# Q and K sorted into rows through DRAM by two whole transfers each, V as the standing operand of the state products, a tile of its own for each output store

## The edit

Q and K of a chunk are written whole to a DRAM tensor (one transfer each) and read back whole, in rows (one each), in place of six transfers each from partition to partition; the gains go the same way, earlier. q with k, and a_re with a_im, lie side by side in DRAM, so each pair is one load. In the state products V stands and K moves; the product comes out turned, so ScalarE copies it to SBUF and TensorE turns it back for VectorE. Each of the six output stores of a batch has its own tile (four of them the tiles of the angles). Banks 2 and 4 change roles. The gains' exponential moves from the end of stage 3 to the middle of stage 2.

```diff
-            def to_rows(rows, cols, landed):
-                for r in range(2):
-                    for i in range(G):
-                        at = r * HD + i * FINE
-                        sp.dma_start(rows[at:at + FINE, :, :], cols(r, i)).then_inc(landed.sem, 16)
-            def keys_across(b, c):
+            def sort_keys(b, c):
                 sp.wait_ge(s_K.sem, s_K.at(b, c + 1))
+                sp.dma_start(k_sorted[c].rearrange("(n p) t -> p n t", p=P),
+                             Kz[c % 2].rearrange("p r (i t) -> p (r i) t", i=G)).then_inc(s_k_out[c % 2].sem, 16)
...
+            def keys_back(b, c):
+                sp.wait_ge(s_k_out[c % 2].sem, s_k_out[c % 2].at(b, c // 2 + 1))
                 if c >= 2:
                     sp.wait_ge(s_score.sem, s_score.at(b, 2 * c - 2))
                 elif b:
                     region_free(b, c)
-                to_rows(KT[c % 2], lambda r, i: Kz[c % 2][:, r, i * P:(i + 1) * P], s_kt_in[c % 2])
+                sp.dma_start(KT[c % 2][0:2 * HD, :, :], k_sorted[c].rearrange("(n h) t -> n h t", h=H))\
+                    .then_inc(s_kt_in[c % 2].sem, 16)
...
                     if c >= 1:
-                        keys_across(b, c + 1)
+                        keys_back(b, c + 1)
+                        queries_back(b, c + 1)
                         if c + 2 < C:
                             load_v(b, c + 2)
-                        queries_across(b, c + 1)
+                    if c + 2 < C:
+                        sort_keys(b, c + 2)
+                        sort_queries(b, c + 2)
...
                     sp.wait_ge(s_mix.sem, s_mix.at(b, 2 * C))
+                    sort_keys(b_next, 0)
+                    sort_queries(b_next, 0)
                     load_qk(b_next, 1)
                     load_v(b_next, 2)
-                    keys_across(b_next, 0)
-                    queries_across(b_next, 0)
-                    gains_across(b_next)
+                    keys_back(b_next, 0)
+                    queries_back(b_next, 0)
                     load_qk(b_next, 2)
-                for n in range(2 * KD - 1):
+                for n in range(KD):
                     store(b, n)
                 if not last:
-                    keys_across(b_next, 1)
-                    queries_across(b_next, 1)
+                    sort_keys(b_next, 1)
+                    sort_queries(b_next, 1)
+                for n in range(KD, 2 * KD - 1):
+                    store(b, n)
+                if not last:
+                    keys_back(b_next, 1)
+                    queries_back(b_next, 1)
                 store(b, 2 * KD - 1)
...
             def keys_values(b, c):
...
                 for h in range(H):
-                    ins = mm(bank[4][0:2 * HD, h * HD:(h + 1) * HD], Kn[:, h, :, :], v_in[c % 3][:, h * HD:(h + 1) * HD])
+                    lo = 64 * (h % 2)
+                    ins = mm(bank[4][lo:lo + HD, 2 * HD * (h // 2):2 * HD * (h // 2 + 1)],
+                             v_in[c % 3][:, h * HD:(h + 1) * HD], Kn[:, h, :, :])
                 ins.then_inc(s_kv.sem, 1)
+            def turn_state(b, c):
+                pe.wait_ge(s_kv_sb.sem, s_kv_sb.at(b, c + 1))
+                if c >= 1:
+                    pe.wait_ge(s_sum.sem, s_sum.at(b, c))
+                for j in range(PAIRS):
+                    ins = t.transpose(heads(bank[2][0:2 * HD, :])[:, j, 0:112], KV[0:112, j, :], ident[0:112, 0:112])
+                ins.then_inc(s_kv_t.sem, 1)
...
             def finish(b, n):
                 dve.wait_ge(s_ch.sem, s_ch.at(b, n + 1))
-                if 2 * KD * b + n >= 2:
-                    dve.wait_ge(s_stored[n % 2].sem, s_stored[n % 2].at(b, n // 2))
-                d.scalar_tensor_tensor(out_sb[:, n % 2, :], channel_bank[n][:, 0:N2], 0.0, x_sb[:, n, :],
+                if b:
+                    dve.wait_ge(s_stored[n].sem, s_stored[n].at(b, 0))
+                d.scalar_tensor_tensor(out_tile[n], channel_bank[n][:, 0:N2], 0.0, x_sb[:, n, :],
                                        ALU.max, ALU.add).then_inc(s_out.sem, 1)
```

More of the change, by code:

```diff
@@ L27, in at, with token_mixer_program @@
         return b * (self.per_batch * self.unit) + (n + self.ahead) * self.unit
-def token_mixer_program(nc, q, k, v, a_re, a_im, U, V, w1, w2, w_tc, w_tok, out):
-    B, S, D = q.shape
+def token_mixer_program(nc, v, qk_rows, a_rows, U, V, w1, w2, w_tc, w_tok, out):
+    B, S, D = v.shape
     HD = 48
@@ L47, in token_mixer_program @@
     assert 2 * D == C * P
+    q_sorted = nc.dram_tensor("q_sorted", [C, 2 * G * P, P], F32)
+    k_sorted = nc.dram_tensor("k_sorted", [C, 2 * G * P, P], F32)
+    gain_sorted = nc.dram_tensor("gain_sorted", [2 * G * P, C - 1], F32)
     w_tok_split = nc.dram_tensor("w_tok_split", [2 * C, P, 2, S], F32)
@@ L77, in token_mixer_program @@
         minus_mid = sb("minus_mid", [P, G, C])
-        gain = sb("gain", [P, G, C - 1])
+        gain = sb("gain", [P, 2, G, C - 1])
         gain_rows = sb("gain_rows", [P, H, C - 1])
@@ L110, in token_mixer_program @@
         out_sb = sb("out_sb", [P, 2, N2])
+        out_tile = [out_sb[:, 0, :], out_sb[:, 1, :], tA[:, :], tB[:, :], tC[:, :], tD[:, :]]
         region_at = nc.sbuf_base
@@ L132, in token_mixer_program, with a_pair @@
         HALVES = 4 * C
+        def a_pair(b, c):
+            if b == 0:
+                return a_first[:, c - 1, :, :] if c else a_in[:, 3, :, :]
+            return a_in[:, c % A_BUFS, :, :]
         def a_part(b, c, j):
-            if b == 0:
-                return a_first[:, c - 1, j, :] if c else a_in[:, 3, j, :]
-            return a_in[:, c % A_BUFS, j, :]
+            return a_pair(b, c)[:, j, :]
         def decay_of(c, i):
@@ L155, in token_mixer_program @@
         score_bank = (bank[6], bank[7])
-        u_bank = [bank[i] for i in (4, 6, 7, 6, 7, 6)]
+        u_bank = [bank[i] for i in (2, 6, 7, 6, 7, 6)]
         theta_bank, rows_bank = bank[6], bank[7]
@@ L177, in token_mixer_program @@
         s_v3 = sem("s_v3", 0)
-        s_a_first = [sem(f"s_a_first{c}", 0, 32) for c in range(C)]
-        s_a_in = [sem(f"s_a_in{i}", 2 if i + A_BUFS < C else 1, 32) for i in range(A_BUFS)]
-        s_qk_in = [sem(f"s_qk_in{i}", C // 2, 32) for i in range(2)]
+        s_a_first = [sem(f"s_a_first{c}", 0, 16) for c in range(C)]
+        s_a_in = [sem(f"s_a_in{i}", 2 if i + A_BUFS < C else 1, 16) for i in range(A_BUFS)]
+        s_qk_in = [sem(f"s_qk_in{i}", C // 2, 16) for i in range(2)]
         s_v_in = [sem(f"s_v_in{i}", C // 3, 16) for i in range(3)]
-        s_qt_in = [sem(f"s_qt_in{i}", C // 2, 2 * G * 16) for i in range(2)]
-        s_kt_in = [sem(f"s_kt_in{i}", C // 2, 2 * G * 16) for i in range(2)]
-        s_gain_in = sem("s_gain_in", 1, 2 * G * 16)
+        s_q_out = [sem(f"s_q_out{i}", C // 2, 16) for i in range(2)]
+        s_k_out = [sem(f"s_k_out{i}", C // 2, 16) for i in range(2)]
+        s_qt_in = [sem(f"s_qt_in{i}", C // 2, 16) for i in range(2)]
+        s_kt_in = [sem(f"s_kt_in{i}", C // 2, 16) for i in range(2)]
+        s_gain_out = sem("s_gain_out", 1, 16)
+        s_gain_in = sem("s_gain_in", 1, 16)
         s_sq = sem("s_sq", C)
@@ L218, in token_mixer_program @@
         s_score_sb = sem("s_score_sb", 2 * C)
-        s_gain = sem("s_gain", 1)
+        s_gain = sem("s_gain", 2)
+        s_kv_sb = sem("s_kv_sb", C - 1)
+        s_kv_t = sem("s_kv_t", C - 1)
         s_sum = sem("s_sum", C - 1)
@@ L253, in token_mixer_program @@
         s_out = sem("s_out", 2 * KD)
-        s_stored = [sem(f"s_stored{i}", KD, 16) for i in range(2)]
+        s_stored = [sem(f"s_stored{i}", 1, 16) for i in range(2 * KD)]
         def piece(n):
@@ L280, in load_a @@
                 loaded = s_a_in[c % A_BUFS] if b else s_a_first[c]
-                for j, src in enumerate((a_re, a_im)):
-                    sp.dma_start(a_part(b, c, j), src[b, c * P:(c + 1) * P, :]).then_inc(loaded.sem, 16)
+                sp.dma_start(a_pair(b, c), a_rows[b, c * P:(c + 1) * P, :].rearrange("p (j d) -> p j d", j=2))\
+                    .then_inc(loaded.sem, 16)
             def load_qk(b, c):
@@ L288, in load_qk @@
                     sp.wait_ge(s_K.sem, s_K.at(b, c - 1))
-                for j, src in enumerate((q, k)):
-                    sp.dma_start(qk_in[c % 2][:, j, :], src[b, c * P:(c + 1) * P, :]).then_inc(s_qk_in[c % 2].sem, 16)
+                sp.dma_start(qk_in[c % 2], qk_rows[b, c * P:(c + 1) * P, :].rearrange("p (j d) -> p j d", j=2))\
+                    .then_inc(s_qk_in[c % 2].sem, 16)
             def load_v(b, c):
@@ L318, in queries_across @@
                     region_free(b, c)
-                to_rows(QT[c % 2], lambda r, i: Qz[c % 2][:, r, i * P:(i + 1) * P], s_qt_in[c % 2])
+                sp.dma_start(QT[c % 2][0:2 * HD, :, :], q_sorted[c].rearrange("(n h) t -> n h t", h=H))\
+                    .then_inc(s_qt_in[c % 2].sem, 16)
             def region_free(b, c):
@@ L326, in region_free, with sort_gains @@
```

(94 more changed lines are left out.)

20 lines of the change are left out of this document (12 added, 8 removed).

## The computation

```python
# stage 1: a decaying complex state per head, read out by q
scale = np.minimum(mag, 0.999) / (mag + 1e-06)
for t in range(S):
    new_re = ar * S_re - ai * S_im
    new_im = ar * S_im + ai * S_re
    kv = np.einsum('bhd,bhe->bhde', k[:, :, t], v[:, :, t])
    S_re, S_im = (new_re + kv, new_im)
    y[:, :, t] = np.einsum('bhd,bhde->bhe', q[:, :, t], S_re)
# stage 2: a rank-32 token mix and a channel MLP
u = x + ((xt @ U) @ V).transpose(0, 2, 1)
x = u + np.maximum(u @ w_ch1, 0.0) @ w_ch2
# stage 3: rotated token mix, then one channel layer
theta = x @ w_theta
u = x + einsum('ts,bsd->btd', w_tok_r, x * cos(theta)) + einsum('ts,bsd->btd', w_tok_i, x * sin(theta))
out = u + np.maximum(u @ w_ch, 0.0)
```

## The kernel as it stood

| | |
|---|---|
| time, median of 2 runs | 934.39 us (932.1 to 936.69) |
| the profiled execution's own time | 932.47 us |
| its span in the trace | 930.7 us |
| PE busy | 768.9 us (83%) |
| DVE, ACT, POOL busy | 492.0, 366.8, 254.6 us |
| mean granted TensorE clock | 0.922 |
| chain that ended last | PE 55%, SyncE's queue 19%, DVE 12%, issue 4%, ACT 4%, DMA 4% |
| of it, the issues of line 303 (Q, K and gains to rows) | 16% |

### Profiler output for the unedited kernel

One profiled execution on the slowest core, in us unless ns is written; L12 is line 12 of the kernel. 1 busy time (PEld: TensorE's weight loads), 2 busy tenths in 40 slices (PEclk: granted clock), 3 DMA queues, 4 the chain that ended last, 5 costly groups with the idle time before them and its releaser, 6 DMA issues.

```text
span 930.7 us, 13253 instructions
## 1 busy us (share of the span) xinstructions
PE 768.9 (83%) x4864; PEld 737.2 (79%) x4864; DVE 492.0 (53%) x895; ACT 366.8 (39%) x815; POOL 254.6 (27%) x241
## 2 busy tenths in 40 slices
PE   0008779788996788999997688999999589999998
PEld 0008759788996787999996577999999477999998
DVE  7955637666644443866644433757644442221544
ACT  5842526845422233754422222765332132131321
POOL 6144836473213124320103123321102220110100
PEclk9997979899999579999999679999999678999999
DMA  9415444537653543011253443003163543100062
GB/s 289 151 34 128 120 119 134 164 102 246 230 177 103 144 120 96 18 59 78 106 200 102 131 117 111 18 1 136 53 216 97 151 130 117 55 1 1 29 217 78
DMA packets 88433, 106.53 MB, mean 114 GB/s; under 512 B 14544, under 2 KB 81360, under 8 KB 88368
## 3 DMA queue, kind: packets, MB, share of 16 engines
q1 hardware_dynamic: 88368, 105.68, 36.2%
HBM read 72.55 MB, written 14.16 MB: 93 GB/s over the span
## 4 chain that ended last, share of the span: by engine, by line
PE 55%; SPq 19%; DVE 12%; issue 4%; ACT 4%; DMA 4%; POOL 1%; DVEq 0%; ACTq 0%; POOLq 0%
PE bank L1142 53%; SPq L303 16%; DVE logr L871 2%; SPq L290 2%; DMA out<-out_sb 1%; DMA stream<-in_w_tok 1%; DMA region<-qk 1%; DVE hT L1052 1%; DVE phasor L908 1%; SPq L296 1%; DVE phasor L917 1%; PE bank L1291 1%; DVE logr L867 1%; ACT hT L709 1%; DVE x_sb L1062 1%
## 5 line engine op out<-in xcount | busy, mean ns | idle before, releaser
L1142 PE MATMUL bank<-hT,w_sb 128*128 128x384 f32 x864 | 166.8, 339 | 7.2 <-DVE hT L1052 7.2
L1142 PE MATMUL bank<-uT,w_sb 128*128 128x384 f32 x864 | 167.3, 341 | 3.4 <-DVE uT L1046 3.4
L1142 PEld LDWEIGHTS bank<-hT,w_sb 128*128 128x128 f32 x864 | 151.8, 189 | 10.4 <-DVE hT L1052 10.4
L1142 PE MATMUL bank<-tok,z 128*128 128x384 f32 x864 | 157.7, 337 | 0.0
L1142 PEld LDWEIGHTS bank<-uT,w_sb 128*128 128x128 f32 x864 | 153.6, 192 | 4.6 <-DVE uT L1046 3.4
L1142 PEld LDWEIGHTS bank<-tok,z 128*128 128x128 f32 x864 | 149.5, 188 | 0.0
L1142 PE MATMUL bank<-region 96*128 96x128 f32 x384 | 65.9, 342 | 41.6 <-DMA region<-qk 26.7
L1142 PEld LDWEIGHTS bank<-region 96*128 96x128 f32 x384 | 60.8, 249 | 47.5 <-DMA region<-qk 29.7
L551 POOL TENSOR_TENSOR stream<-stream,shrink 128x384 f32<-128x384 f32 x24 | 26.5, 1105 | 253.4 <-DMA stream<-in_k 189.4
L1052 DVE SCALAR_TENSOR_TENSOR hT<-bank,hT 128x384 fp32r<-128x384 f32 x96 | 53.0, 553 | 79.2 <-ACT hT L709 79.2
L709 ACT ACTIVATE hT<-bank 128x384 fp32r<-128x384 f32 x96 | 46.1, 480 | 81.4 <-PE bank L1142 81.4
(11 more groups left out here) (122 smaller groups left out, 1272.6 us busy)
## 6 DMA issues: line engine op xcount, KB each, us to landing
tok<-w_tok_split SPq DMA_DIRECT2D x48, 768.0 KB, 4.4
region<-stream SPq DMA_DIRECT2D x144, 64.0 KB, 2.4
region<-qk SPq DMA_DIRECT2D x144, 64.0 KB, 2.4
w_tok_split<-tok_part SPq DMA_DIRECT2D x24, 384.0 KB, 3.0
stream<-in_q SPq DMA_DIRECT2D x24, 192.0 KB, 2.6
stream<-in_k SPq DMA_DIRECT2D x24, 192.0 KB, 2.6
w_raw<-in_w SPq DMA_DIRECT2D x12, 384.0 KB, 7.0
stream<-in_v SPq DMA_DIRECT2D x24, 192.0 KB, 3.4
```

Of the source, the lines that this page charges most:

```text
L1142: return t.matmul(o, lhsT, rhs, start=start, stop=stop, is_transpose=turned)
```

## A guess before measuring

SyncE's queue and what waits for it were taken to bound the attention stages. Some 35 us of idle time and about 15 from the clock, less up to 10 for transposes: net 39, from 934.4 to 895 us, range 877 to 917.

## On the chip

The edit saved 7.2% of the run time.

The kernel after took 870.8 us (median of 11 runs, 862.5 to 880.5), the kernel before 936.7 us in the same session (10 runs, 931.2 to 943.3): a ratio of 0.9285, 95% interval 0.925 to 0.932, about 66 us. The ratio compares fast executions only, so two of the kernel after (879.8 and 880.5 us, over 1.5% above its fastest) stand in its median and not in the ratio. The two profiled executions lie closer together than that, with spans of 930.7 and 873.5 us, because the one of before ran 4 us under its median and the one of after 4 us over. So the traces account for 57 us.

A forecast was written before the change was run, and what follows sets the result against it.

The forecast's parts named there:

- the main mechanism: Attention stages: SyncE's queue and what waits for it set the pace, not TensorE; the clock falls with idle time.
- The queue's part: SyncE's queue, attention stages: twelve Q and K issues of 8.26 us per chunk become four of some 2.8 us.
- TensorE's idle time: Four attention stages of about 290 us: TensorE busy 232.6 us, idle 57 us, of which some 35 go.
- the 8 us waits: Second batch's attention stage: state products waited 7.97 us for output tiles behind row transfers; own tiles remove this.
- the term for the clock and the products: TensorE in the attention stages: about 15 us back from the clock, up to 10 us lost to new transposes.
- the steadier clock: TensorE in the attention stages: less idle time steadies the clock, which gives back about 15 us.
- the transposes of the turned product: State products: four transposes and a copy add about 0.5 us of TensorE a chunk, 10 us at most.
- The round trip: Rows through DRAM: about 7 us out and back, started a chunk ahead, covered by some 17 us of TensorE's work.
- The slower outcome (958 us): Queue serialises trips over 9 us: 24 chunks wait 2 us, batches start 4 us later; slower by over 2%: chance 0.04.
- What was laid aside as "nothing" at a batch's start: Batch's start: the round trip is bare, but the twelve issues were bare too, so no cost was counted.

The follow-up runs named there:

- direct rows: The kernel after with Q, K and the gains sent from partition to partition by six issues each again, in the old queue order: 922.1 us, ratio to before 0.987.

## Looking back

### Why the prediction was wrong, and what was right in it

Forecast were 895 us with a range of 877 to 917; the kernel took 870.8 us. The direction and the main mechanism held, the size did not: a gain of 66 us instead of 39.

**The main cause: issue time on SyncE's queue.** Twelve row transfers per chunk took 8.26 us to issue and held up everything else on that queue, loads, stores and the next rows; four now take 1.6 us (2.8 were forecast), and a chunk of the second batch takes 8.6 us instead of 11.7. With the rows sent from partition to partition again, in the old order of the queue, and all the rest of the change kept, the kernel took 922.1 us, so 51 of the 66 us hang on this part. With the whole change kept and sixteen small, useless transfers issued per chunk it took 945.4 us, and the DMA engines were less busy in that run than without them (0.68 and 0.79 in the second attention stage). It is the issuing that costs, not the moving. The Trainium skill has this case in its page Perfetto Trace Analysis, section What "DMA-bound" means: a kernel can be bound by the issuing engine's sequencer, whose track is then solid with slices that are no data movement. The traces agree: the queue had 19% of the chain that ended last, 23% with the direct rows and 0% after the change, and in the middle chunks of the kernel before its issues stand with hardly a gap (0.1 us), 10.3 us a chunk.

**The queue's part was right, TensorE's idle time was read too small.** The prediction put TensorE's idle time in the attention stages at 57 us, from windows of 290 us. Those windows were laid badly: the third and the fourth began 25 and 36 us late and reached 14 and 25 us into dense stages, which have little idle time. Cut at the stages' real ends (326.3 us), the idle time was 80.1 us. Of it 29.9 us went; the forecast was 35. That the two lie close is in part luck: the prediction gave no working for the 35 beyond the 8 us waits, and of the waits that it named only those for output tiles went (24.1 us), while the waits for rows stayed.

**The step that failed is the term for the clock and the products.** The prediction gave 15 us to the steadier clock and took 10 us off for the transposes of the turned product, 5 us net. TensorE's busy time in those stages fell by 37.5 us. Two things make it up.

- The state products with V standing fell from 42.0 to 20.3 us, a term that the sum did not have at all; the transposes that it did have cost 11.9 us. So the trade saved 9.8 us where a loss of up to 10 was counted. With K standing in the otherwise changed kernel the products took 37.1 us, so of the 9.8 about 4.9 are the clock's doing and 4.9 the turned product's, an estimate from one trace each.
- The remaining 27.7 us are other matmuls of these stages, which the change left as they were. The groups of scores, outputs and transposes that both kernels have give 25.3 of it (194.7 and 169.4 us). They ran at a mean granted clock of 0.91 of full speed where it had been 0.80, and a busy time of 236.4 us (246.2 less 9.8) scaled by 0.80 / 0.91 would lose 28.6 us, an estimate that fits.

So the clock gave back about 33 us (27.7 + 4.9) and not 15. The two levels of the clock, 1.2 and 2.4 GHz, show in the scores of the second batch: in both kernels the sixteen matmuls took 1.95 to 2.05 us behind waits of up to 1.45 us, and 3.00 to 3.78 us behind waits of 2.92 to 5.20 us. A wait that goes was therefore paid back about twice here: 29.9 us of idle time, and about as much in busy time. The size of the term could have been bounded from the kernel before: 246 us busy at a mean clock of 0.80 leave, by estimate, at most 49 us to win.

By the traces the sum is then 29.9 us of idle time and 37.5 us of busy time, less 9.9 us for dense stages that became longer, 57.4 us in all, against 35 + 15 - 10 = 40 forecast. The rest up to 66 us is where the two profiled executions lie about their medians.

**The round trip was longer than forecast, and TensorE waited no longer for rows than before.** Some 7 us were counted for out and back; K took 8.1 to 8.8 us and Q 9.7 us. The slower outcome (958 us) was tied to trips of over 9 us that would make each of 24 chunks wait 2 us, 48 in all. Q's trip did pass 9 us, and TensorE's waits for rows did come to 42.0 us, but they had been 41.5 us before, so nothing was added: the trip starts a chunk ahead and most of it is covered. The queue did wait for ways out to land before it issued what stood behind, as that outcome had it, 76.4 us in all (58.4 for K, 18.0 for Q), but it had the time to spare. These waits of TensorE's are now the largest left, and the landing of transfers has 13% of the chain (4% before); what a shorter trip would give was not tried. What was laid aside as "nothing" at a batch's start held: the first scores of the second to fourth batch waited 0.93 us, nothing and nothing, where it had been 1.45, 0.79 and 0.83.

**The own store tiles were worth less than the wait that they took away.** That wait was 24.1 us in all at three batch boundaries, 8 us each. With two tiles in turn and the short queue the kernel took 879.7 us, 9 us more than with six (14 by the ratios), and the wait was 9.2 us. In the full queue the tiles hardly helped: with the direct rows, own tiles, standing V and merged loads together gained 12.5 us over the kernel before (922.1 against 934.6), and TensorE then waited 76.3 us for rows, where it had waited 41.5 us for rows and 24.1 us for tiles. The name beside a wait is that of the last in line, not of the cause. The Trainium skill, in DMA: Bandwidth & Descriptors, section Issuing engines are not separate DMA queues, calls the time to initiate a transfer usually small relative to the transfer. Each issue was the shorter part here too, 0.6 us against 2.4 us of landing for 64 KB. But by the measurement that does not make it harmless: with one queue for all, twelve issues added up to 8.26 us a chunk while the landings overlapped.

**What stays open.** The standing V alone is worth some 9 us by the medians (880.2 us with K standing again), but the intervals overlap, and its shape was not told apart from where the products are written. The merged loads, the earlier gains and the stores' new order in the queue were not tried alone. The dense stages grew by 9.9 us over four batches, 8.7 of them TensorE's busy time; with all tiles back at their old addresses the matmuls' rate was that of before (3.12 us for eighteen, 3.17 after the change), but the dense stages stayed 7.5 us longer than before and the time at 872.3 us.

### What to carry to other kernels

When one queue issues everything, add up its issue time per pass and hold it against the pass: 8.3 us of a chunk's 11.7 for the rows alone was the bound here, and 1.6 us is not. The cost is not in proportion: eight useless issues of 0.46 us more per chunk cost 17 us, sixteen cost 75. Fewer and larger transfers were then worth moving the rows twice and a longer trip, because the trip could start one pass ahead. Lay the windows of a stage at its real ends before you read its idle time. Count a removed wait with the clock that TensorE gets back, and don't book a wait as gain before the cause behind it is found: taken away while the queue stayed full, it came back under another name.

### What the runs showed of the hardware that was not expected

The time to issue a transfer did not follow its size or its number of pieces in these traces. A transfer of 384 KB in 768 pieces of 512 bytes from SBUF to DRAM took 0.38 to 0.54 us on the queue, one of 64 KB in 128 such pieces from partition to partition 0.60 us, and one of 8 KB in 16 pieces 0.46 us.

Sixteen matmuls of 48 standing and 96 moving columns took 0.87 us at the full clock, sixteen of 96 standing and 48 moving 1.48 us; the groups of 320 took 20.3 us, and 37.1 us with K standing in the otherwise changed kernel. The first kind also writes to two places in turn, and no run separates the two.

The rate of some dense float32 matmuls changed with where the tiles lie: 3.17 us for eighteen after a tile of 60 bytes a partition had grown to 120, and 3.12 us with all tiles behind it back in their places. Others did not change: the 864 of the token mix took 157.7 us in the kernel before and in the kernel after, and 157.8 us with the tiles back.
